# Finer steps in a linear-attention and mixture kernel, and the product of two weights from high and low parts

## The edit

The product w3 @ w_out is made from high and low parts in three fp32r products in place of one fp32 product. w_out is loaded into `raw` and split into the buffers of the second weight half; w3 comes in 16 slices through `weighted`, now three wide, and is split into the expert buffers `h`. Ten matmuls on zeros stand ahead of all other TensorE work. The attention steps are cut finer: a level is scaled in one step and selected in the next, the states are made in four parts, and the next tile is prepared ahead. The input planes of later tiles are loaded one by one. No attention step is placed between the beginning of an expert visit and the sums of the visit before, and x is reloaded and split earlier.

```diff
-    PIECES_AFTER = [{"prepare": 4, "level": 3, "turn_k": 2, "update": 1, "state": 8, "y": 2, "tile": 6}] * 2 + [
-        {"prepare": 9, "level": 8, "turn_k": 6, "update": 6, "state": 12, "y": 8, "tile": 8}] * (NT - 2)
+    PIECES_AFTER = [{"level": 1, "selected": 3, "turn_k": 1, "update": 1, "state": 1, "diag": 2, "y": 2, "tile": 5}] * 2 + [
+        {"level": 3, "selected": 4, "turn_k": 4, "update": 3, "state": 3, "diag": 3, "y": 6, "tile": 6}] * (NT - 2)
+    STATE_PARTS = 4
+    WARM = 10
+    W3_SLICES = 2 * FT
+    W34_AFTER_PART = {7: 2, 8: 2, 9: 2, 10: 2, 11: 2, 12: 2, 13: 2, 14: 3, 15: 2, 16: 3, 17: 2, 18: 1, 19: 3, 20: 2}
...
-        weighted = sb("weighted", [P, 2, TN])
+        weighted = sb("weighted", [P, KT, TN])
...
-        def unit_parts(t, p0, p1, steps):
+        def unit_parts(t, p0, p1, steps, loads):
+
             halves_here = range(p0 // NP, p1 // NP)
-            steps.append(("prepare", t, p0, p1))
-            yield "prepare"
+            cut_up = t > 0
+            if t == 0:
+                steps.append(("prepare", t, p0, p1))
+                yield "prepare"
             for li in range(NL):
                 steps.append(("level", t, p0, p1, li))
+                steps.append(("scale", t, p0, p1, li))
+                if cut_up:
+                    yield "level"
+                steps.append(("select", t, p0, p1, li))
                 if p0 == 0:
                     for c in {3: (0, 1), 5: (2, 3)}.get(li, ()):
                         steps.append(("diag_mult", t, c))
                         for c in (0, 1):
                             steps.append(("diag_sum", t, c))
                             steps.append(("diag_load", t, c + 2))
-                yield "level"
+                if t == 0 and p0 and li == NL - 1:
+                    steps.append(("prepare", 1, 0, PAIRS))
+                yield "selected"
             for h in halves_here:
                 steps.append(("turn_k", t, h))
                 yield "turn_k"
                 steps.append(("update", t, h))
-                if h == halves_here[-1]:
-                    if p0 == 0:
-                        for c in (2, 3):
-                            steps.append(("diag_sum", t, c))
-                            if t + 1 < NT:
-                                steps.append(("diag_load", t + 1, c - 2))
-                    steps.append(("state", t, p0, p1))
-                    steps.append(("diag_set", t, p0, p1))
-                yield "state" if h == halves_here[-1] else "update"
+                if h < halves_here[-1]:
+                    yield "update"
+            if p0 == 0:
+                for c in (2, 3):
+                    steps.append(("diag_sum", t, c))
+                    if t + 1 < NT:
+                        steps.append(("diag_load", t + 1, c - 2))
+            if cut_up:
+                yield "update"
+            for part in range(STATE_PARTS):
+                steps.append(("state", t, p0, p1, part))
+                if cut_up:
+                    yield "state"
+            steps.append(("diag_set", t, p0, p1))
+            if 0 < t < NT - 1:
+                steps.append(("prepare", t + 1, 0, PAIRS))
+            yield "diag"
             for h in halves_here:
                 steps.append(("y", t, h))
                 steps.append(("y_out", t, h))
                     if t + 1 < NT:
                         steps.append(("keep_state", t))
                     if t + 2 < NT:
-                        steps.append(("unit_load", t + 2, 0))
-                        steps.append(("unit_load", t + 2, 1))
+                        loads.extend(("plane_load", t + 2, half, plane) for half in range(NHALF) for plane in range(3))
                 yield "tile" if h == NHALF - 1 else "y"
...
+                        if loads:
+                            steps.append(loads.pop(0))
...
         def first_weights(steps):
             for ft in range(FT):
                 for part in range(W34_PARTS):
+                    i, later = divmod(ft * W34_PARTS + part, 2)
+                    if not later:
+                        if i + NW < W3_SLICES:
+                            steps.append(("w3_load", i + NW))
+                        if i + 1 < W3_SLICES:
+                            steps.append(("w3_split", i + 1))
                     steps.append(("w34", ft, part))
                     yield
                 steps.append(("w34_out", ft))
                 steps.append(("w34_store", ft))
-                if ft + NW < FT:
-                    steps.append(("w3_load", ft + NW))
...
         def first_part(steps, att):
             weights = first_weights(steps)
+            steps.append(("warm",))
             for step in count():
                 if step == 1:
                     steps.append(("diag_load", 0, 0))
                     steps.append(("diag_load", 0, 1))
+                if step == 5:
+                    for piece in range(SPLITS):
+                        steps.append(("wout_split", piece))
+                if step == 6:
                     steps.append(("half_load", 0, 0))
                     steps.append(("half_load", 0, 1))
+                    steps.append(("w3_split", 0))
                 if step in (9, 12):
                     steps.append(("unit_load", 1, step // 12))
                 if step == 14:
                     steps.append(("probs_load",))
-                if step in (10, 12, 14, 16):
-                    steps.append(("half_split", 0, step // 2 - 5))
+                if step in (11, 13, 14, 16):
+                    steps.append(("half_split", 0, (11, 13, 14, 16).index(step)))
                 if step == 17:
                     steps.append(("half_load", 1, 0))
                     steps.append(("half_load", 1, 1))
                     steps.append(("probs_norm",))
                 run(att)
-                if step >= 4:
-                    run(weights)
+                for _ in range(W34_AFTER_PART.get(step + 1, 0)):
...
+            to_go, hold = 0, False
+
+            def split_early(u):
+
+                return 1 < u < U_ALL - 1 and PASS_OF[u] != PASS_OF[u + 1]
+
+            def reload(u):
+                g, t = VISITS[u]
+                while g == 0 and ("y_out", t, NHALF - 1) not in steps:
+                    run(att)
+                steps.append(("x_reload", u))
             def piece(what, *index):
                 nonlocal to_go
                 steps.append((what, *index))
                 to_go -= 1
-                while to_go <= 0:
+                while to_go <= 0 and not hold:
...
+                    hold = u > 0 and ft < LAG
...
                     if (s - LAG) % FT == FT - 1:
                         steps.append(("tile_sums", (s - LAG) // FT))
+                        hold = False
                 elif within:
                     steps.append(("h_low", s))
                 if not within:
                     continue
                 if ft == 2 and 1 <= u <= E * NT:
                     steps.append(("x2_store", u - 1))
-                if ft == 3:
-                    if u + 1 < E * NT:
-                        steps.append(("p_load", u + 1))
-                    if DIRECT <= u + 1 < U_ALL:
-                        next_g, next_t = VISITS[u + 1]
-                        while next_g == 0 and ("y_out", next_t, NHALF - 1) not in steps:
-                            run(att)
-                        steps.append(("x_reload", u + 1))
+                if ft == 3 and u + 1 < E * NT:
+                    steps.append(("p_load", u + 1))
+                while ft == FT - 1 and u + 1 < DIRECT and ("x_split", u + 1, KT - 1) not in steps:
+                    run(att)
+                if ft == (1 if u == 1 else 0) and not split_early(u) and DIRECT <= u + 1 < U_ALL:
+                    reload(u + 1)
+                if ft == FT - 1 and split_early(u + 1) and DIRECT <= u + 2 < U_ALL:
+                    reload(u + 2)
                 if ft == 4 and 0 < g < E:
                     steps.append(("x2_load", u))
-                if ft in (4, 5, 6) and DIRECT <= u + 1 < U_ALL:
-                    steps.append(("x_split", u + 1, ft - 4))
-                while ft == FT - 1 and u + 1 < DIRECT and ("x_split", u + 1, KT - 1) not in steps:
-                    run(att)
+                split_at = 1 if split_early(u) else SPLITS
+                if split_at <= ft < split_at + KT and DIRECT <= u + 1 < U_ALL:
+                    steps.append(("x_split", u + 1, ft - split_at))
...
+            def unit_load(t, h):
+                for plane in (0, 2, 1):
+                    plane_load(t, h, plane)
+
+            def w3_load(i):
+                ft, half = divmod(i, 2)
+                eng.dma_start(weighted[:, i % NW, :].rearrange("p (k f) -> p k f", k=FT // 2),
+                              w3T.rearrange("(k p) f -> p k f", p=P)[:, half * FT // 2:(half + 1) * FT // 2, ft * P:(ft + 1) * P]
+                              ).then_inc(w3_loaded[i % NW], 16)
```

(260 more changed lines are left out.)

35 lines of the change are left out of this document (14 added, 21 removed).

## The computation

```python
# attention, per batch b and head h (4 x 8, seq 768, head_dim 48)
f = 1 / (1 + exp(-f_logit))
state = f[t][:, None] * state + outer(k[t], v[t])
y[t] = q[t] @ state
# mixture of 4 experts, x = y as (3072 tokens, 384), p = normalised domain_probs
out += p[:, e:e+1] * (relu(x @ w1[e]) @ w2[e])          # 384 -> 1024 -> 384
# last layer, on the mixture's output
result = ((x @ m2_w1) * (x @ m2_w2)) @ w3 @ w_out       # 384 -> 1024 -> 1024 -> 384
```

## Baseline

| what | value |
|---|---|
| median of three runs | 1338.2 us |
| profiled execution | 1330.98 us, span 1329.2 us |
| TensorE busy | 1268.7 us (95%) |
| VectorE busy | 532.0 us (40%) |
| ScalarE busy | 349.7 us (26%) |
| GpSimd busy | 291.1 us (22%) |
| TensorE busy in the first 500 us (sum of its windows) | 443.8 us |
| TensorE busy from 500 us to the end | 824.9 us of 829 |
| chain that ended last | PE 85%, DVE 9%, issue 2%, DMA 2% |

### Profiler output for the unedited kernel

The page is one execution under the profiler, slowest core; times in us unless marked ns, Lnnn a source line. Parts: engine busy times, 40 slices in busy tenths (PEclk is TensorE's granted clock), DMA queues, the critical chain, the costliest instruction groups (busy, mean ns, idle before and its releaser), DMA issues.

```text
span 1329.2 us, 26229 instructions
## 1 busy us (share of the span) xinstructions
PE 1268.7 (95%) x11824; PEld 1031.5 (78%) x11824; DVE 532.0 (40%) x717; ACT 349.7 (26%) x583; POOL 291.1 (22%) x219
## 2 busy tenths in 40 slices
PE   5978898998999999999999999999999999999999
PEld 4656776777777787888888888888888888888887
DVE  4656666375375485322222222222222322322222
ACT  1233223324314224222311232122212222222221
POOL 2214023035035134001311231133314301001000
PEclk9989999999999999999999999999999999999999
DMA  9855534625525234211422342234323210110100
GB/s 298 222 167 155 154 99 151 180 82 192 159 104 204 74 103 129 81 56 57 173 79 80 103 151 79 80 103 150 127 80 96 71 48 0 48 48 1 48 24 24
DMA packets 60528, 142.18 MB, mean 107 GB/s; under 512 B 6080, under 2 KB 30784, under 8 KB 60416
## 3 DMA queue, kind: packets, MB, share of 16 engines
q1 hardware_dynamic: 60416, 140.50, 33.1%
HBM read 108.97 MB, written 29.93 MB: 105 GB/s over the span
## 4 chain that ended last, share of the span: by engine, by line
PE 85%; DVE 9%; issue 2%; DMA 2%; ACT 1%; SPq 1%; POOL 0%; DVEq 0%; ACTq 0%
PE acc L971 11%; PE hps L971 11%; PE acc L973 11%; PE acc L972 11%; PE hps L973 11%; PE hps L972 11%; PE ring L995 4%; PE acc L1068 3%; PE ring L971 2%; PE ring L973 2%; PE ring L972 2%; DVE faded L856 2%; DVE states L859 2%; DVE x_lo L908 1%; DVE fqk L821 1%
## 5 line engine op out<-in xcount | busy, mean ns | idle before, releaser
L971 PE MATMUL hps<-x_hi,w_half_hi 128*128 128x512 f32 x720 | 286.2, 398 | 16.5 <-DVE h_lo L931 15.3
L931 DVE SCALAR_TENSOR_TENSOR h_lo<-hps,h_hi 128x512 fp32r<-128x512 f32 x192 | 132.2, 691 | 397.2 <-ACT h_hi L794 397.1
L972 PE MATMUL hps<-x_lo,w_half_hi 128*128 128x512 f32 x720 | 282.4, 392 | 0.0
L973 PE MATMUL hps<-x_hi,w_half_lo 128*128 128x512 f32 x720 | 282.4, 392 | 0.0
L794 ACT ACTIVATE h_hi<-hps 128x512 fp32r<-128x512 f32 x192 | 114.9, 599 | 553.3 <-PE hps L973 552.8
L971 PE MATMUL acc<-h_hi,w_half_hi 128*128 128x512 f32 x576 | 229.2, 398 | 7.4 <-DVE weighted L957 5.5
L973 PE MATMUL acc<-h_hi,w_half_lo 128*128 128x512 f32 x576 | 225.4, 391 | 0.8 <-issue 0.8
L972 PE MATMUL acc<-h_lo,w_half_hi 128*128 128x512 f32 x576 | 225.2, 391 | 0.0
L679 POOL TENSOR_TENSOR w_half_lo<-raw,w_half_hi 128x768 fp32r<-128x768 f32 x72 | 133.2, 1855 | 196.3 <-ACT w_half_hi L786 196.2
L971 PEld LDWEIGHTS hps<-x_hi,w_half_hi 128*128 128x128 f32 x720 | 136.1, 189 | 48.6 <-DVE h_lo L931 17.0
L973 PEld LDWEIGHTS hps<-x_hi,w_half_lo 128*128 128x128 f32 x720 | 136.4, 189 | 29.1
(11 more groups left out here) (83 smaller groups left out, 1240.3 us busy)
## 6 DMA issues: line engine op xcount, KB each, us to landing
raw<-w SPq DMA_DIRECT2D x32, 768.0 KB, 6.3
x_dram<-x SPq DMA_DIRECT2D x24, 768.0 KB, 4.1
x_raw<-y_dram SPq DMA_DIRECT2D x22, 768.0 KB, 7.6
fqk<-att_in SPq DMA_DIRECT2D x36, 448.0 KB, 8.0
x<-x_dram SPq DMA_DIRECT2D x18, 768.0 KB, 6.5
p_bc<-probs_dram SPq DMA_DIRECT2D x24, 256.0 KB, 6.2
v_sb<-v_in SPq DMA_DIRECT2D x6, 768.0 KB, 12.6
qn_sb<-qn_in SPq DMA_DIRECT2D x24, 192.0 KB, 3.9
```

Source lines behind the costliest of these rows:

```text
L931: eng.scalar_tensor_tensor(lo[:, :], hps[s % 2][:, :], 0.0, hi[:, :].bitcast(F32), ALU.max, ALU.subtract).then_inc(h_lo_done, 1)
L971: eng.matmul(bank, l_hi, r_hi, start=start, stop=False)
L972: eng.matmul(bank, l_hi, r_lo, start=False, stop=False)
L973: return eng.matmul(bank, l_lo, r_hi, start=False, stop=stop)
```

## Timing with the edit

Run time went down by 0.78%.

The changed kernel takes 1328.2 us (median of seven runs, 1323.3 to 1329.88) against 1338.2 us before (seven runs, 1332.63 to 1342.31): a ratio of 0.9922, with a 95% interval of 0.9896 to 0.9947. It is faster by 10 us where 27 were forecast. (The diff above stands twice in a row; the copies are the same.) The profiled execution of before, 1330.98 us, is faster than all seven of those runs, so the two traces, with spans of 1329.2 and 1326.9 us, show less of the gain than the medians do.

What follows compares the result with a forecast made beforehand. TensorE was taken to bound the kernel, losing time only early. Product 9, splits -4, attention ahead 4, tile 1 6 and later tiles 12 summed to 27 us off 1338, or 1311 us, expected between 1291 and 1330.

Steps and rivals of the forecast that it cites:

- TensorE bounds the kernel late, and only the first 500 us can gain: Whole kernel: TensorE busy without a gap from 650 to 1000 us, with 56 us idle in the first 500 us.
- The finer steps are worth 18 us: Idle time from 50 to 500 us: about 6 us from tile 1's shorter attention, about 12 from later tiles.
- The weight product gains 9 us: Weight product at the start: 192 fp32r matmuls take 33 to 36 us instead of 44, gaining about 9 us.
- Of 22 us of added VectorE work, 4 us show: Splits on VectorE: 16 subtractions of 1.0 us and some 6 us for w_out, of which 4 us show.
- The attention runs ahead while the weights arrive, 4 us: Start of the kernel: attention no longer stands behind the weights' transfer, recovering 4 of the 14 us idle there.
- The way to the other side: Tile 0's attention: 22 us of added VectorE work makes TensorE wait, ending about 1346 us; chance of slower 0.06.

## Looking back

### Why the prediction was right in its direction and wrong in its size

The forecast was 27 us, 1311 us in all; the kernel gained 10. The main cause of the small gain is that the product from high and low parts, forecast to bring 9 us in sum, cost 10 to 14 us: TensorE stood 16.9 us in the first 110 us for low parts of w3 that were not ready. The finer steps brought 21 to 23 us, and half of that or more was given back. With the product back in fp32 and the finer steps kept, the kernel took 1314.5 us against the 1328.2 us of the whole change; with the product in parts but without the subtractions that make low parts, it took 1312.2 us.

The steps of the forecast, one by one:

- TensorE bounds the kernel late, and only the first 500 us can gain. This held: from 650 to 1000 us both traces have TensorE busy for all 350 us.
- The finer steps are worth 18 us, 6 from a shorter attention of tile 1 and 12 from the later tiles. Alone they measured 21 to 23 us (0.9846 of the time before), but that the sum came near is in part luck. Tile 1 did not get shorter: with the product in fp32 it took 66 us (92.4 to 158.3 us, from the last ScalarE copy of tile 0's x to that of tile 1's) where it had taken 63. What follows took 1151.2 us against 1176.8, twice the gain forecast. From there on TensorE had waited 5.5 us for weighted sums, as forecast, and 15.3 us for low parts of `h`, which the forecast did not name; both waits are gone. From 180 to 500 us TensorE's idle time fell from 23.1 to 10.6 us of 320, and its mean clock rose from 0.97 to 0.99.
- The weight product gains 9 us because 192 short matmuls take 33 to 36 us in place of 44. The pitch, the time from one matmul to the next, was right at the full clock: the chain shows 0.17 to 0.18 us. But the saving on TensorE hardly shortened the kernel even without the subtractions: it then took 1312.2 us, 2.3 us under the fp32 product, and the two intervals overlap. By the Trainium skill, "FP8 and Floating Point Precision", section "TensorE Precision Notes", true fp32 takes four passes through the array, so that three products save one in four (an estimate). This case agrees in size: 44 us before, and 192 x 0.175 = 34 us.
- Of 22 us of added VectorE work, 4 us show, because VectorE has idle time there. This is the step that failed, and not because the work was larger. The subtractions for w3 took 13.1 us (a median of 0.69 us each, not 1.0) and those for w_out 3.6. With the 16 for w3 kept on VectorE, but waiting for no copy and with TensorE waiting for the copies alone, the kernel took 1316.7 us. What was priced as occupancy was a dependence: load, copy by ScalarE, subtraction, and then TensorE, whose instructions run in one list and which therefore holds the attention's matmuls back too. The fp32 product needed nothing from VectorE and filled TensorE while VectorE worked for the attention. The new one stood behind that very work: from 60 to 70 us TensorE was busy 3.89 us of 10, before the change 9.81, and without subtractions 8.87. TensorE's wait for w3 fell from 16.9 to 5.4 us with the waits taken away, and the time by 10 to 12 us; with no subtractions the wait fell to 1.5 us and the time by 12 to 16 (ratios and medians).
- The attention runs ahead while the weights arrive, 4 us. It does not show: the product began at 30.1 us in place of 20.0, behind the split of w_out (3.55 us of the chain) and of the first slice, and from 20 to 30 us TensorE was busy 3.95 us of 10.
- The way to the other side that the forecast named: VectorE's added work falls on tile 0's attention, TensorE waits on VectorE, and the time ends at about 1346 us. The place was right, and TensorE did wait on VectorE. The mechanism was the wait for low parts and not the amount of work, and the gain of the finer steps kept the time at 1328.2 us.

The clock is a part of the loss that was not foreseen. After TensorE's wait of 6.1 us the granted clock from 68 to 76 us was 0.50, the lower of its two levels, 1.2 GHz, and a matmul of the product then took 0.32 us and not 0.175. Three of them take 0.96 us, more than the 0.69 us of one fp32 matmul before (2.78 us for four). TensorE was busy for all of these 8 us, work of 4 us at the full clock (an estimate from that row). By the Trainium skill, "TensorE: Matmul & The Clock Gate", section "Wait — 56ns, not 53.3ns?", matmuls start N / 1.2 GHz apart at the low clock, by an estimate 0.32 us for 384 columns, as the trace has it. For the full clock the same section has N / 2.4 GHz + 2.5 ns, by an estimate 0.1625 us, where the trace shows 0.17 to 0.18. The clock is not the whole loss: from 20 to 50 us it was 0.75 without the subtractions as well, where nothing was lost, and with the subtractions for w3 on GpSimd it was 1.00 from 50 to 80 us and the time was still 1323.1 us. How much it makes by itself was not separated.

What stays open is how the wait divides between VectorE standing in line and TensorE waiting for whoever subtracts. With the 16 subtractions on GpSimd the kernel took 1323.1 us, TensorE still waited 14.2 us, and VectorE no longer stood; but GpSimd is slower at them and has its own attention work.

### What to carry to other kernels

When a product is rewritten so that its operands must first be prepared by another engine, price the chain from the load to the matmul and where each engine's ordered list makes it wait, not the added busy time. TensorE that is full because plain fp32 needs no preparation can be worth more than fewer passes that arrive late. Time the two halves of a combined change apart: here one brought 21 to 23 us and the other took 10 to 14 back.

### What the runs showed of the hardware that was not expected

- One fp32 matmul stands in the trace as two records: 64 matmuls of 384 columns are 128 records, and eight records take 2.78 us.
- Ten fp32 matmuls of zeros at the start did not leave a higher clock behind. They held TensorE 10.31 us, and the first matmuls of the product were 0.32 us apart with them and without them.
- The granted clock that the profile gives is not to be trusted early in these traces; the pitch of the matmuls is. In the kernel without those ten matmuls it reads 1.00 from 20 to 50 us, while matmuls of 384 columns stand 0.32 us apart until 37.6 us and 0.17 us apart after that.
- A subtraction of 128x512 into fp32r took 0.69 us (median) on VectorE and 1.28 us on GpSimd.
